# Another order of GpSimd's work at the start of each batch: after VectorE's maxima of k, q's subtraction before the fold of the features

### What is the reference?

```python
q_s = np.exp(q - np.max(q, axis=-1, keepdims=True)); q_s = q_s / (q_s.sum(-1, keepdims=True) + 1e-09)
k_s = np.exp(k - np.max(k, axis=2, keepdims=True));  k_s = k_s / (k_s.sum(2, keepdims=True) + 1e-09)
x = einsum('bhsd,bhde->bhse', q_s, einsum('bhsd,bhse->bhde', k_s, v))   # batch 8, 8 heads, 576 tokens, 64
x = x.transpose(0, 2, 1, 3).reshape(8, 576, 512)
x_prev = x shifted by one token
xk = mu_k * x + (1 - mu_k) * x_prev;  xr = mu_r * x + (1 - mu_r) * x_prev
x2 = sigmoid(xr @ w_r) * (np.maximum(xk @ w_k, 0.0) ** 2 @ w_v)          # 1024 hidden
u = x2 + real(fft(fft(x2, axis=1), axis=2));  un = layer norm of u
out = u + np.maximum(un @ w_ch1, 0.0) @ w_ch2                            # 2048 hidden
```

### What was edited?

In each loop iteration GpSimd now waits until VectorE has made the maxima of k of the next batch, then subtracts q's maxima from the first half of q, and only then folds the features of the half done before. The same operations are issued, with one wait more.

```diff
         def batch(b, beside):
+            if beside:
+                pool.wait_ge(kpm_ready, b + 2)
+                q_sub(b + 1, 0)
             fold_features(2 * b - 1)
-            if beside:
-                q_sub(b + 1, 0)
             mixed_lo_r(b, 1)
             if beside:
                 q_sub(b + 1, 1)
```

### What did one profiled run look like?

The page is one execution under the profiler, slowest core; times in us unless marked ns, Lnnn a source line. Parts: engine busy times, 40 slices in busy tenths (PEclk is TensorE's granted clock), DMA queues, the critical chain, the costliest instruction groups (busy, mean ns, idle before and its releaser), DMA issues.

```text
span 1555.7 us, 25385 instructions
## 1 busy us (share of the span) xinstructions
PE 1507.4 (97%) x9232; PEld 1357.4 (87%) x9232; DVE 906.4 (58%) x1620; ACT 593.1 (38%) x1108; POOL 480.8 (31%) x328
## 2 busy tenths in 40 slices
PE   4799999999999999998999999999999999999999
PEld 3799999999999999988888888888888888888887
DVE  6657464647464645389968677326842496226523
ACT  4565464645454555344434422223132223222121
POOL 3534242515151516588717323001210031002100
PEclk9999999999999999999999999999999999999999
DMA  9541415150505003287669975526562555246631
GB/s 197 123 109 45 111 42 117 35 121 30 121 30 121 30 30 92 94 309 261 207 203 347 379 252 197 178 95 230 176 230 95 202 192 188 95 149 216 200 124 68
DMA packets 197592, 235.18 MB, mean 151 GB/s; under 512 B 122565, under 2 KB 144262, under 8 KB 195462
## 3 DMA queue, kind: packets, MB, share of 16 engines
q1 hardware_dynamic: 196454, 234.09, 46.7%
q10 hardware_dynamic: 1056, 0.00, 0.0%
HBM read 173.23 MB, written 60.82 MB: 150 GB/s over the span
## 4 chain that ended last, share of the span: by engine, by line
PE 87%; DVE 8%; issue 2%; ACT 1%; SPq 1%; DMA 1%; DVEq 0%; POOL 0%; ACTq 0%
PE bank L332 27%; PE bank L334 26%; PE bank L333 26%; PE bank L927 2%; PE bank L954 2%; PE bank L1081 1%; PE bank L940 1%; DVE y_lo L1834 1%; PE bank L1093 1%; DVE kmix L1564 1%; DVE qmax L1616 1%; DVE kmix L1562 1%; DVE kmix L1566 0%; DMA x_scratch<-x2o 0%; ACT prev L1296 0%
## 5 line engine op out<-in xcount | busy, mean ns | idle before, releaser
L332 PE MATMUL bank<-ring,h_split 128*128 128x512 f32 x576 | 224.6, 390 | 0.0
L334 PE MATMUL bank<-ring,h_split 128*128 128x512 f32 x576 | 224.1, 389 | 0.0
L333 PE MATMUL bank<-ring,h_split 128*128 128x512 f32 x576 | 224.1, 389 | 0.0
L332 PE MATMUL bank<-uf,ring 128*128 128x512 f32 x512 | 201.7, 394 | 1.7 <-DVE uf L1904 1.7
L334 PE MATMUL bank<-uf,ring 128*128 128x512 f32 x512 | 199.6, 390 | 0.0
L333 PE MATMUL bank<-uf,ring 128*128 128x512 f32 x512 | 199.3, 389 | 0.0
L2184 POOL TENSOR_TENSOR unT<-unT 128x1024 f32<-128x1024 f32 x16 | 39.5, 2482 | 400.0 <-DVE uf L1972 305.7
L332 PE MATMUL bank<-sq_hi,wv_hi 128*128 128x288 f32 x512 | 160.8, 314 | 0.5 <-DVE sq_lo L1742 0.3
L332 PE MATMUL bank<-xk_hi,wk_hi 128*128 128x288 f32 x512 | 154.6, 302 | 6.6 <-DVE sq_lo L1742 4.8
L1747 DVE SCALAR_TENSOR_TENSOR bank<-bank,relu 128x288 f32<-128x288 f32 x128 | 59.2, 462 | 171.9 <-ACT relu L1336 171.7
L333 PE MATMUL bank<-xk_lo,wk_hi 128*128 128x288 f32 x512 | 152.0, 297 | 0.0
(11 more groups left out here) (218 smaller groups left out, 3536.4 us busy)
## 6 DMA issues: line engine op xcount, KB each, us to landing
ring<-w_scratch SPq DMA_DIRECT2D x176, 512.0 KB, 4.2
w_scratch<-ring SPq DMA_DIRECT2D x28, 512.0 KB, 5.1
kn<-in_k SPq DMA_DIRECT2D x64, 144.0 KB, 3.2
vn<-in_v SPq DMA_DIRECT2D x64, 144.0 KB, 3.6
x_scratch<-x2o SPq DMA_DIRECT2D x64, 144.0 KB, 2.0
x2f_scratch<-x2f SPq DMA_DIRECT2D x32, 288.0 KB, 2.7
x2fT<-x2f_scratch SPq DMA_DIRECT2D x8, 1152.0 KB, 7.8
un<-u_scratch SPq DMA_DIRECT2D x9, 1024.0 KB, 7.6
```

The costliest lines, as they stand in the source:

```text
L332: nc.tensor.matmul(out_, l_hi, r_hi, start=first, stop=False)
L333: nc.tensor.matmul(out_, l_hi, r_lo, start=False, stop=False)
L334: return nc.tensor.matmul(out_, l_lo, r_hi, start=False, stop=last)
```

### How long did it take before?

| What | Value |
|---|---|
| time, median of three | 1563.7 us |
| profiled execution: its own time, its span | 1557.48 us, 1555.7 us |
| TensorE matmul (PE) busy | 1507.4 us, 97% |
| VectorE (DVE) busy | 906.4 us, 58% |
| ScalarE (ACT) busy | 593.1 us, 38% |
| GpSimd (POOL) busy | 480.8 us, 31% |
| share of PE in the chain that ended last | 87% |
| share of DVE in that chain | 8% |
| mean granted TensorE clock | 0.998 |

### What happened to the run time?

Change in run time: -0.26%.

The changed kernel took 1557.30 us, the median of 20 runs (1554.84 to 1564.13), beside 1562.91 us for 20 runs of the kernel before (1556.88 to 1565.9). The ratio is 0.9974, with a 95% interval from 0.9962 to 0.9985: 0.26% faster, or 4.1 us of 1562.91.

What follows compares the result with a forecast made beforehand. TensorE was taken to bound the kernel, busy 97% of the span. Removing its 0.40 us wait in 6 batches returns at most 2.4 us from 1563.7, making 1561.3 us; expected 1561.5 us, range 1557.5 to 1565.5 us.

Steps and rivals of the forecast that it cites:

- this wait is what can be won: TensorE's turn on L880: weight load waits 0.40 us for VectorE's last maximum of k, matmul 0.17 us, once per batch.
- GpSimd's folds are what makes the maxima slow: VectorE's maxima beside GpSimd's folds: 1.56, 1.72 and 1.20 us, a fold 1.80 us; the 96x512 maximum alone 0.69 us.
- at least 1.03 us: VectorE's three maxima of k: saving per batch without folds beside them, from 0.18, 0.34 and 0.51 us.
- most of what VectorE saves becomes its idle time: VectorE's saving beyond TensorE's 0.40 us per batch turns idle, as its next operation waits for ScalarE's relu.
- nobody waits for GpSimd, whose list moves back by some 3 us: GpSimd's later folds: some 3 us back, but 9.42 us idle before its next low part; folded halves wanted half a batch later.
- The way to slower that I had named: Late folds stretch VectorE's product work and k's subtraction, 1.0 us twice in 6 batches: 1575 us; slower by over 0.5%: 0.03.
- 6 x 0.40 = 2.4 us is all that the change returns: TensorE's L880 wait removed in 6 batches: at most 2.4 us, making 1561.3 us, 0.15% below 1563.7.

### Why was the prediction right, and where its sum fell short?

**That TensorE waits for VectorE's maxima of k (three operations, L1562, L1564 and L1566) at one place per batch, where it turns the last of them on L880, and that this wait is what can be won: right, and it is the main cause.** The wait, 0.40 us for the weight load and 0.17 us for the matmul, vanished, and the time between two turns went from 76.91 us to 76.57 us: 0.35 us in each of 6 batches, 2.1 us. These are about half of the 4.1 us that the ratio shows; the other half goes with how many runs lost TensorE's clock, and is told further below. When GpSimd's old order was kept, so that the maxima stayed as slow as before (1.56, 1.72 and 1.19 us), and only TensorE's turn was moved behind its next product, the batch took 76.60 us. When GpSimd stood aside as in the changed kernel but the last maximum was made three times, so that it was ready 0.08 us later behind the first maximum than before the change, TensorE waited 0.21 us again, a batch took 77.01 us and the kernel's ratio to the one before was 0.9994 (0.9974 to 1.0013).

**That GpSimd's folds are what makes the maxima slow: right.** With GpSimd waiting, and its four folds of the features so out of the way, the maxima took 1.21, 1.22 and 0.69 us instead of 1.56, 1.72 and 1.20 us, 1.36 us less, where I had put at least 1.03 us. The wait alone, with GpSimd's folds still ahead of its subtraction of q's maxima, did as much as the whole change (76.53 us a batch, ratio 0.9972). The new order alone, without the wait, did harm: the kernel took 1579.23 us beside 1562.53 us, ratio 1.0113 (1.0079 to 1.0146), as one maximum took 4.44 us instead of 1.22 us beside q's subtraction and TensorE waited some 2.5 us for it in a batch. The Trainium skill says why, in "SBUF — State Buffer", section "Who interferes with whom": a VectorE instruction with both inputs in SBUF contends with a GpSimd instruction that reads SBUF, and the lock is exclusive. The trace agrees: both engines' instructions lengthen in turn when they meet, while k's subtraction, which has one input in PSUM, took 1.75 us beside a fold of 0.81 us, as long as without one.

**That most of what VectorE saves becomes its idle time: right.** It saves 1.36 us a batch and TensorE 0.35 us. VectorE's idle time before its next operation, which waits for ScalarE's relu, grew from 0.37 us to 1.78 us, and the idle time before the next such operation fell from 0.83 us to 0.44 us: 1.02 us more in all, which is what is left of the 1.36 us.

**That nobody waits for GpSimd, whose list moves back by some 3 us: right that nobody waits, with the size off.** The last fold ended 3.8 us later (218.26 instead of 214.46 us), but the list of folds and subtraction as a whole only 1.1 us later (218.26 instead of 217.18 us), as the folds were no longer stretched: they took 0.80 us each. GpSimd was still idle for 7.80 us before its next low part, where it had been 9.42 us. The way to slower that I had named, late folds that stretch the products' VectorE work and k's subtraction, did not come about: those took 0.46 to 0.47 us and 1.75 us in both kernels. (Its price, 1.0 us twice in each of 6 batches on 1563.7 us, makes 1575.7 us, not 1575.)

**That 6 x 0.40 = 2.4 us is all that the change returns: wrong as the sum for the measured time.** The median fell by 5.6 us (1562.91 to 1557.30), the mean by 3.7 us, and the ratio gives 4.1 us. Applied to the 1563.7 us known beforehand the ratio makes 1559.6 us, within my range of 1557.5 to 1565.5; the median itself lies 0.2 us below it. I took 0.40 us of the weight load's wait where the batch gave 0.35 us. The missed term is larger: I read the spread of the runs before (1559.29 to 1565.9) as noise around one value, but it is two clusters. In a profile of the changed kernel that took 1562.91 us, TensorE's granted clock fell in the Fourier stage, with means of 0.82 and 0.75 in two stretches of 20 us in which another profile of it has 1.00. The upper cluster of the kernel before is 5.7 us above the lower (1563.94 against 1558.25 us). Of the kernel before, 12 of 20 runs lay in the upper cluster, of the changed one 5 of 20, so that its median lay in the lower: that is why the medians stand further apart than the ratio says. Within the lower cluster the change is worth 2.2 us (1558.95 to 1556.73), the loop's 2.1; the smaller share adds an estimated (12 - 5) / 20 x 5.7 = 2.0 us. Together these are 4.2 us, close to the 4.1 us of the ratio. That the sum gave a time inside the range owes something to the width of the range: about half of what was measured is not in the sum.

**What stays open: why the changed kernel loses clock less often.** Over all comparisons 41 of 64 runs of the kernel before took 1561 us or more, and 9 of 32 of the changed one (10 of 32 by a mean clock of 0.993 or less), though the Fourier stage is the same code. With stretched maxima but TensorE's turn moved later, so that it did not wait, it was 0 of 10; with the late maximum and the wait kept but no stretching, 3 of 12. Neither explains it alone on so few runs. TensorE was also about equally busy ahead of the fall at some 733 us: 18.63 us from 700 to 720 us and 9.95 us from 720 to 732 us, against 18.62 and 10.21 us in the profile of the kernel before, which kept the clock. What of the 4.1 us comes from there can't be promised to the change.

### What carries over to other kernels?

Look for instances of one operation that take longer than others, and for what GpSimd does at that moment; where VectorE's operation has two SBUF inputs and lies ahead of a wait of the bottleneck engine, keep GpSimd out of it with a wait, and put nothing long there: beside a subtraction of 2.76 us the locked-out maximum lost 3.2 us, beside folds of 0.80 us the three maxima together 1.36 us. If only the late result hurts, moving its reader one product later on the bottleneck engine does the same with no new wait (76.60 us a batch, against 76.57 us). When a change of some 0.1% is timed, look first whether the runs form clusters, compare within them, and count the clusters apart.

### What did the runs show of the hardware that was not expected?

- A 96x1024 maximum on VectorE took 4.44 us instead of 1.22 us when it met q's subtraction on GpSimd. It began 1.09 us after it, and it ended at 219.68 us, so that with its usual 1.22 us it can have started to work only at 218.46 us (an estimate). By then GpSimd had ended the subtraction (217.83 us) and nearly a fold (217.79 to 218.59 us, 0.80 us, not stretched): VectorE was kept out over two GpSimd instructions in a row. With folds alone on GpSimd, before the change, the two engines alternated: maxima of 1.56, 1.72 and 1.20 us, folds of 1.80, 1.80 and 1.24 us.
- TensorE's granted clock is full in the loop of the profiles of the kernel before and of the changed one (1.00 from 130 to 650 us). Then, in one of two profiled executions of the changed kernel, it fell to the half level in the Fourier stage (0.50 from 736 to 748 us). Runs whose mean clock shows such a loss are 5.7 us longer.
- With the new order alone, without the wait, TensorE waited 2.4 to 3.3 us at L880 in each of six batches. Behind three of these waits its granted clock fell to the half level for some 4 us (0.50 from 140 to 144 us), behind the three others it did not. Two batches that begin with such a fall took 82.04 and 80.78 us, the ones without it 79.24 to 79.27 us.
